# The first chunk's input brought forward by one attention step, its products gathered in step 16

## What was changed

The load of the first chunk and everything that hangs on it (squares, sums, the reciprocal root) come one step earlier. The eight normalisations go from step 15 and `front()` to step 14 (seven) and the start of step 15 (one); the eight differences go from `front()` into step 15, one after each tile. ScalarE's high parts move up by some tiles, and the seven products stand all in step 16. In `front()` the four quadrant readers come before the weights' low parts. In the later chunks the spread of the reciprocal roots is issued ahead of the weights of the same unit.

```diff
--- before.py
+++ after.py
@@ -65,7 +65,7 @@
 SETUP = 4
 
 
-LOAD_AT, SUMS_AT = 11, 13
+LOAD_AT, SUMS_AT = 10, 12
 
 
 FACTOR = (0, 4, 1, 5, 3, 2, 6)
@@ -87,16 +87,17 @@
                 ("q", "t8", "v7", "v8", "t9"), ("v9", "t10", "q"))
 TENSOR_TAIL = (("t0", "v0", "v1", "t1"), ("t2",), ("v2", "v3", "t3"), ("t4", "v4", "t5"), ("v5", "v6"),
                ("t6", "t7"), ("v7", "v8", "t8"), ("t9",), ("t10", "v9"))
-FRONT_AT = {(PAIRS, 0): 0, (PAIRS, 4): 1, (PAIRS, 5): 2, (PAIRS, 7): 3, (PAIRS + 1, 0): 4,
-            (PAIRS + 1, 3): 5, (PAIRS + 1, 6): 6}
-
-
-FRONT_HI = {(PAIRS - 1, 8): 0, (PAIRS, 3): 1, (PAIRS, 4): 2, (PAIRS, 5): 3, (PAIRS, 6): 4, (PAIRS, 7): 5,
-            (PAIRS + 1, 0): 6}
+FRONT_AT = {(PAIRS, 0): 0, (PAIRS, 1): 1, (PAIRS, 2): 2, (PAIRS, 3): 3, (PAIRS, 4): 4, (PAIRS, 5): 5,
+            (PAIRS, 7): 6}
+
+
+FRONT_HI = {(PAIRS - 1, 0): (0,), (PAIRS - 1, 7): (1, 2), (PAIRS - 1, 8): (3,), (PAIRS, 0): (4,),
+            (PAIRS, 1): (5,), (PAIRS, 2): (6,)}
 FRONT_SQUARES = {(LOAD_AT, 5): 0, (LOAD_AT, 7): 2, (LOAD_AT + 1, 0): 1, (LOAD_AT + 1, 2): 3}
 FRONT_SUMS = {(LOAD_AT + 1, 1): 0, (LOAD_AT + 1, 3): 1, (LOAD_AT + 1, 5): 2, (LOAD_AT + 1, 6): 3,
               (LOAD_AT + 1, 8): 4, (LOAD_AT + 2, 1): 5}
-FRONT_NORM = {(PAIRS - 1, 1): (0, 0), (PAIRS - 1, 3): (0, 1), (PAIRS - 1, 5): (1, 0), (PAIRS - 1, 7): (1, 1)}
+FRONT_NORM = {(PAIRS - 2, 2): (0, 0), (PAIRS - 2, 3): (0, 1), (PAIRS - 2, 4): (1, 0), (PAIRS - 2, 5): (1, 1),
+              (PAIRS - 2, 6): (1, 2), (PAIRS - 2, 7): (1, 3), (PAIRS - 2, 8): (0, 2), (PAIRS - 1, 0): (0, 3)}
 FRONT_PARTS = {(PAIRS - 1, 1): (0, 0), (PAIRS - 1, 2): (0, 1), (PAIRS - 1, 3): (0, 2), (PAIRS - 1, 4): (0, 3),
                (PAIRS, 6): (1, 0), (PAIRS, 7): (1, 1), (PAIRS, 8): (1, 2), (PAIRS + 1, 0): (1, 3)}
 
@@ -583,9 +584,9 @@
                 K, u = divmod(U, FU)
                 if u == 0 and K < LAST:
                     load_next_x(K)
-                weights_ahead(2 * U + 2)
                 if u == 3 and K < CHUNKS - 1:
                     spread_rstd(K + 1)
+                weights_ahead(2 * U + 2)
                 if loaded(2 * U + 3):
                     weights_ahead(2 * U + 3)
                 if U + 1 < UNITS:
@@ -1021,22 +1022,21 @@
                         squares(0, FRONT_SQUARES[at, t])
                     if at == SUMS_AT and t == 7:
                         store_rstd(0)
-                    if (at, t) in FRONT_HI:
-                        input_hi(0, FRONT_HI[at, t])
+                    if at == PAIRS and t == 1:
+                        first_copy(0, 0)
+                    for i in FRONT_HI.get((at, t), ()):
+                        input_hi(0, i)
                     if (at, t) in FRONT_PARTS:
                         part_hi(*FRONT_PARTS[at, t])
-                    if at == PAIRS and t == 0:
-                        first_copy(0, 0)
-                    if at == PAIRS and t == 5:
+                    if at == PAIRS and t == 3:
                         silu_first(0)
-                    if at == PAIRS + 1 and t == 1:
+                    if at == PAIRS + 1 and t == 0:
                         silu_rest(0, 1)
-                    if at == PAIRS + 1 and t in (5, 7):
-                        part_hi(2, t - 5)
-                        part_hi(2, t - 4)
-                    if at == PAIRS + 1 and t == 6:
                         out_rows_hi(0, 0)
                         out_rows_hi(0, 1)
+                    if at == PAIRS + 1 and t in (1, 5):
+                        part_hi(2, t // 2)
+                        part_hi(2, t // 2 + 1)
                     if at == 0 and t == 1:
                         hi_parts_0(1)
 
@@ -1289,6 +1289,8 @@
                         sum_squares(0, FRONT_SUMS[at, t])
                     if (at, t) in FRONT_NORM:
                         normalise_next(0, *FRONT_NORM[at, t])
+                    if at == PAIRS - 1 and t > 0:
+                        difference(0, t - 1)
 
 
             def add(to, a, U, phase, pos):
@@ -1381,30 +1383,22 @@
 
                 dve.wait_ge(s_tr, GROUPS * (PAIRS - 1))
                 input_lo(0, 0)
-                normalise_next(0, 1, 2)
-                normalise_next(0, 1, 3)
-                normalise_next(0, 0, 2)
-                normalise_next(0, 0, 3)
-                for n in range(6):
-                    difference(0, n)
                 input_lo(0, 1)
                 input_lo(0, 2)
                 sum_two(0, 0)
-                difference(0, 6)
-                difference(0, 7)
                 input_lo(0, 3)
                 input_lo(0, 4)
                 sum_three(0, 0)
                 input_lo(0, 5)
                 quadrant(0, 0, 1)
                 input_lo(0, 6)
+                quadrant(0, 0, 2)
+                quadrant(0, 0, 3)
                 for i in range(4):
                     part_lo(1, i)
-                quadrant(0, 0, 2)
                 for i in range(4):
                     part_sum(2, i)
                 out_rows_lo(0, 0)
-                quadrant(0, 0, 3)
                 out_rows_lo(0, 1)
                 part_lo(2, 0)
                 part_lo(2, 1)
```

## The computation

```python
# q, k, v: (4, 8, 576, 64) f32; tau = 0.02
scores = q @ k.T / sqrt(64)                       # per batch and head
thresh = max(scores) - tau                        # per row
scores = where(scores >= thresh, scores, -1e9)
attn = exp(scores - max) / (sum + 1e-9)
x = (attn @ v)  -> (2304 tokens, 512)
# first MoE-like layer, d_ff = 1536
xn = x / sqrt(mean(x*x) + 1e-6) * rms_g
x = (silu(xn @ w_gate) * (xn @ w_val)) @ w_out
# second layer: the same without the normalisation
out = (silu(x @ w_gate2) * (x @ w_val2)) @ w_out2
```

## The kernel as it stood

| | before |
|---|---|
| median of three runs | 1178.28 us |
| profiled execution, its span | 1174.76 us, 1173.0 us |
| TensorE busy over the span | 1123.1 us (96%) |
| VectorE, ScalarE, GpSimd busy | 780.6, 551.1, 245.0 us |
| TensorE busy in 285 to 295, 295 to 305, 305 to 315, 315 to 325 us | 8.20, 6.89, 7.66, 8.61 us |
| VectorE busy in the same stretches | 8.86, 9.06, 3.93, 7.33 us |
| TensorE's granted clock in 305 to 315 us | 0.83 (1.00 in the other stretches from 225 to 405 us) |
| TensorE busy in 345 to 355, 365 to 375, 385 to 405 us | 10.00, 10.00, 20.00 us |

### Its profile

One profiled execution on the slowest core, in us unless ns is written; L12 is line 12 of the kernel. 1 busy time (PEld: TensorE's weight loads), 2 busy tenths in 40 slices (PEclk: granted clock), 3 DMA queues, 4 the chain that ended last, 5 costly groups with the idle time before them and its releaser, 6 DMA issues.

```text
span 1173.0 us, 18640 instructions
## 1 busy us (share of the span) xinstructions
PE 1123.1 (96%) x6572; PEld 989.2 (84%) x6572; DVE 780.6 (67%) x1660; ACT 551.1 (47%) x1024; POOL 245.0 (21%) x294
## 2 busy tenths in 40 slices
PE   4899999999799989999999999999999999999997
PEld 4677777676589979999999999889999999999996
DVE  6788888889688686554665455887856446644542
ACT  4788888877554433432233223544334222432222
POOL 3888888889300000000000000000000000000000
PEclk9999999999999999999999999999999999999999
DMA  4555455652386656945457542686575654565431
GB/s 116 132 135 126 109 122 127 172 105 60 111 323 260 203 190 243 351 168 193 171 194 282 195 167 79 239 316 249 199 279 232 226 219 150 206 212 209 155 133 54
DMA packets 80268, 217.40 MB, mean 185 GB/s; under 512 B 28480, under 2 KB 42816, under 8 KB 70976
## 3 DMA queue, kind: packets, MB, share of 16 engines
q1 hardware_dynamic: 77680, 216.10, 54.1%
q10 hardware_dynamic: 2512, 0.30, 0.2%
HBM read 149.33 MB, written 58.21 MB: 177 GB/s over the span
## 4 chain that ended last, share of the span: by engine, by line
PE 83%; DVE 6%; issue 3%; POOL 3%; ACT 2%; DMA 2%; SPq 0%; DVEq 0%; POOLq 0%; ACTq 0%
PE psum L734 14%; PE psum L736 13%; PE psum L735 13%; PE psum L630 6%; PE psum L659 6%; PE psum L683 5%; PE psum L795 4%; PE psum L796 4%; PE psum L793 4%; PE psum L779 4%; PE psum L780 4%; PE psum L781 4%; DVE h_raw L1296 1%; DMA r<-rstd 1%; ACT probs_t L912 1%
## 5 line engine op out<-in xcount | busy, mean ns | idle before, releaser
L734 PE MATMUL psum<-xs,w_ring 128*128 128x384 f32 x1008 | 342.2, 340 | 13.9 <-DVE two_sum L1296 6.2
L736 PE MATMUL psum<-xs,w_ring 128*128 128x384 f32 x1008 | 339.3, 337 | 0.0
L735 PE MATMUL psum<-xs,w_ring 128*128 128x384 f32 x1008 | 338.9, 336 | 0.0
L734 PEld LDWEIGHTS psum<-xs,w_ring 128*128 128x128 f32 x1008 | 189.6, 188 | 27.8 <-DVE two_sum L1296 9.5
L735 PEld LDWEIGHTS psum<-xs,w_ring 128*128 128x128 f32 x1008 | 189.8, 188 | 5.2
L736 PEld LDWEIGHTS psum<-xs,w_ring 128*128 128x128 f32 x1008 | 190.0, 188 | 0.0
L1055 ACT ACTIVATE h_hi<-h_raw 128x384 fp32r<-128x384 f32 x144 | 75.6, 525 | 215.1 <-DVE h_raw L1327 130.3
L630 PE MATMUL psum<-k_stack,q_stack 128*128 128x288 f32 (+2 forms) x672 | 120.3, 320 | 14.9 <-DVE q_stack L1189 10.4
L1202 DVE TENSOR_REDUCE neg_max<-psum 128x1 f32<-128x576 f32 x144 | 108.3, 752 | 29.6 <-PE psum L630 27.9
L1217 DVE SCALAR_TENSOR_TENSOR probs<-psum,thresh,probs 128x576 f32<-128x576 f32 x144 | 117.1, 813 | 15.7 <-ACT probs L902 14.4
L912 ACT ACTIVATE probs_t<-psum 128x512 f32<-128x512 f32 (+1 forms) x176 | 100.1, 569 | 51.8 <-PE psum L659 50.7
(11 more groups left out here) (100 smaller groups left out, 1688.9 us busy)
## 6 DMA issues: line engine op xcount, KB each, us to landing
w_ring<-w_parts SPq DMA_DIRECT2D x48, 1792.0 KB, 7.4
w_parts<-w_ring SPq DMA_DIRECT2D x24, 1792.0 KB, 8.3
wo_raw<-wo SPq DMA_DIRECT2D x36, 512.0 KB, 8.3
k_raw<-kT SPq DMA_DIRECT2D x30, 288.0 KB, 4.5
q_stack<-q_split SPq DMA_DIRECT2D x60, 144.0 KB, 2.5
w_raw<-wg SPq DMA_DIRECT2D x12, 512.0 KB, 4.4
w_raw<-wv SPq DMA_DIRECT2D x12, 512.0 KB, 4.3
y<-stage SPq DMA_DIRECT2D x3, 1536.0 KB, 6.4
```

What stands on the lines that cost most here:

```text
L734: pe.matmul(dst, w_hi, x_hi, start=(fresh and k == 0), stop=False, skip_group_check=True)
L735: pe.matmul(dst, w_hi, x_lo, start=False, stop=False, skip_group_check=True)
L736: mm = pe.matmul(dst, w_lo, x_hi, start=False, stop=(k == 1), skip_group_check=True)
```

## Timing with the edit

The edit saved 0.67% of the run time.

| | before | after |
|---|---|---|
| median (8 runs each) | 1175.61 us | 1168.05 us |
| lowest, highest | 1172.33, 1178.73 us | 1166.58, 1172.28 us |
| span of the profiled execution | 1173.0 us | 1165.4 us |
| TensorE busy | 1123.1 us | 1119.2 us |

The ratio is 0.9933 with a 95% interval of 0.9919 to 0.9947: the change makes the kernel faster by 7.9 us (6.2 to 9.5). The predicted 1176.0 us, range 1171.0 to 1181.0, was too slow.

A forecast was written before the change was run, and what follows sets the result against it. TensorE and VectorE were both taken as nearly full in the attention steps, VectorE alone binding at the boundary. 5 us more delay minus 7 us gained gave -2 us, so 1176.0 us, range 1171.0 to 1181.0.

The forecast's parts named there:

- gained at the attention's end: Boundary after the attention: the VectorE chain leaves, saving TensorE's 3.70 us wait, most later input waits and clock loss; 7 us.
- more delay in steps 14 and 15: Attention steps 14 and 15: VectorE's earlier normalisations and differences leave about 7 us of delay, 5 us more than before.
- the moved spread: Later chunks: issuing the reciprocal roots' spread ahead of the weights should cost nothing; no gain was counted.
- the load at step 10: Attention step 10: the earlier load should cost nothing, as TensorE stays full after 345 us.
- The clock's part: From 285 to 325 us: granted clock of 0.83 in one 10 us stretch costs TensorE about 1.5 us more.
- The rival: Attention: slowed GpSimd holds row scaling and transposes, 10 us delay, 1182 us; slower by over 0.3% given 0.17.

## Review

### Why the prediction was wrong

The forecast weighed about 7 us gained at the attention's end against about 5 us more delay in steps 14 and 15, gave the moved spread nothing, and came to 2 us less.

**The main cause of the miss is the spread.** The forecast said that the load at step 10 and the moved spread "should cost nothing, as TensorE stays full after 345 us", and its sum has no term for what the spread could gain. That step failed. TensorE was full in the windows that had been read (to 405 us), but in 410 to 415 us it was busy for 1.68 us of 5, behind a VectorE that had waited for exactly this transfer, and in the 5 us after that its granted clock was 0.66. The chain of waits of the kernel before leads through 16.05 us of the roots' store and 7.15 us of the spread. TensorE was busy beside the chain for its first 23 us; the last 3.32 us of it were bare. With the spread alone put ahead of the weights the kernel was 6.0 us faster (4.1 to 7.9), by these values the larger part of the measured 7.9 us (6.2 to 9.5). With everything changed but the spread it was 3.9 us faster (2.0 to 5.9).

**A part of the miss is the starting point.** The forecast counted 2 us down from 1178.28 us, the median of three runs of the kernel before; over eight runs this median is 1175.61. So 2.7 of the 8.0 us between the forecast 1176.0 and the measured 1168.05 come from where it began and not from the change.

**How the order acts.** The spread was issued behind a 512 KB load and a 1792 KB store. Behind them it landed after 7.2, 8.2 and 9.7 us in three traces, ahead of them after 5.0, 5.4 and 5.6 us in three others. Putting it ahead also holds the weights back until the roots are stored; that alone, with the spread still behind, gained nothing (ratio 1.0007, 0.9995 to 1.0018; landing 9.7 us). So it is the spread's own place, and not what runs beside the roots' store. The page "DMA: Bandwidth & Descriptors" of the Trainium skill (section "Queues, rings and completion order") says that each DMA engine takes the descriptors of a ring in order; the landing times here agree with that.

**Why more than the trace's 3.8 us.** From one product, at 384.50 us before, to another, at 438.83, TensorE takes 50.54, 50.54 and 50.55 us in the three traces with the spread ahead, and 54.33, 56.20 and 56.48 us in the three with it behind. These are six kernels with one trace each. The losses of 3.8, 5.7 and 5.9 us are made up of 2.2, 2.8 and 4.6 us more wait and 1.6, 2.8 and 1.3 us of slower clock behind it. The trace of the kernel before shows the least of the three, so 3.8 us need not be its usual loss; how its other executions lost their time was not traced.

**The attention's end was right in kind and nearly in size.** The delay: TensorE is idle for 5.2 us more from 260 to 300 us (7.4 instead of 2.2), where 5 us had been forecast; VectorE binds steps 14 and 15 (busy for 39.9 of these 40 us, 36.0 before). That this came out is in part luck: the sixteen normalisations and differences took 14.5 us there, not the 11.5 of the forecast, and VectorE filled more of its gaps. The gain: 6.8 us of idle time and an estimated 1.7 us of clock from 300 to 320 us, 8.5 us instead of the forecast 7. Net that is 3.3 us by the windows, and with the spread as before the kernel was 3.9 us faster (2.0 to 5.9), where 2 had been forecast. The clock's part is not sure: in the trace of that kernel the granted clock fell to 0.87 at 300 to 310 us all the same.

**The rival did not come.** GpSimd slowed by VectorE's added work was said to hold back the row scaling and delay the attention by 10 us. The effect is there and small: in steps 14 and 15 four row scalings took 3.22 us instead of 2.92 and five took up to 3.96 instead of 3.64, while the last four, which before ran beside VectorE's chain, took 3.51 instead of 5.42. It is rather VectorE that paid, with 1.80 us for a normalisation beside GpSimd and 0.60 for one that began while GpSimd was idle. The page "SBUF — State Buffer" of the Trainium skill (section "Who interferes with whom") says of the port that both share that a VectorE operation with two inputs from that memory contends with a GpSimd operation that reads it; the 1.80 and 0.60 us agree. Another normalisation took 0.60 us beside row scalings, and there three scalings took 2.51 us instead of 2.19.

**Packing the products is not what gained.** With the products spread over the two tail steps as before, and the rest of the change in place, the ratio was 0.9916 (0.9898 to 0.9934). A loss of 3 us, which had been thought possible, is excluded by that; a difference of a microsecond or two stays open.

### What to carry to other kernels

Read every part of a diff against the trace at the place where it acts: the order of two lines in a DMA queue, acting some 100 us later, was worth 6.0 us alone here (4.1 to 7.9), against 3.9 us (2.0 to 5.9) for the rearranged steps that the change was named for. A long transfer in the chain of waits is no loss while the matmul engine is busy beside it, so read on to the transfer's end and look for the wait that ends last there. Here a transfer of 384 KB that VectorE's next operation needed did better in the queue ahead of 2.3 MB that nothing waited for yet; try that order where a trace shows such a wait.

### What had not been expected of the hardware

The store of the second chunk's roots, 3 KB, took 14.2 to 16.1 us to land in the four traces where its landing was read, about twice as long as the median 1792 KB weight transfer (8.3 us). It is issued 0.7 us behind such a transfer and a 512 KB load. The same store for the other two chunks took 7.3 to 12.0 us where it was read; no run separates the causes.

The price of a wait of TensorE was more than the wait. With 3.32, 3.92 and 5.72 us of it at the same product the granted clock fell below 1.00 in the 10 us around it (to 0.66, to 0.64 and to 0.79 in its lowest 5 us), and the way from that product to the next mark, 23.19 us without the long wait, took 24.75, 26.01 and 24.49 us. The slower clock thus cost 1.3 to 2.8 us, and not the most behind the longest wait.
